# Layer-2 weight sums of a three-layer attention/MLP kernel: five of eight units kept in layer 1's last slot, three moved into layer 2's first tile

### What is the reference?

```python
def reference(q, k, v, moe_w_in, moe_w_out, moe2_w_in, moe2_w_out):   # cut
    a = attn(q, k, v)                # (4, 8, 576, 64): attention over sequences averaged by 4,
                                     # repeated by 4, plus attention over 7 neighbours
    x = a.transpose(0, 2, 1, 3).reshape(2304, 512)
    h = np.maximum(x @ moe_w_in, 0.0)             # layer 1: 512 -> 2048
    x = h * h @ moe_w_out                         #          2048 -> 512
    h = x @ moe2_w_in                             # layer 2: 512 -> 2048
    g = np.maximum(h, 0.0) + np.log1p(np.exp(-np.abs(h)))
    return g @ moe2_w_out                         #          2048 -> 512
```

### Which lines change?

The sums of units 0 to 4 (`EARLY = 5`) are still made in the last slot of layer 1 and go through DRAM. Those of units 5, 6 and 7 are made in layer 2: raw weights are loaded into two new buffers (`st2_a`, `st2_b`), GpSimd sums them (`s2_sums`), ScalarE writes the high parts straight into `w_hi` (`s2_hi`) and GpSimd the low parts into `w_lo` (`s2_lo`). Unit 5 is made in the plain stage, units 6 and 7 in the units k = 2 to 5 of the first tile. The store of unit 0 and the load of raw unit 3 move into slot 6's part of the queue's program, ahead of `load_xp`. GpSimd's sums of x for the next tile each wait for one more unit (`t + 3` for `t + 2`). On VectorE, `sum_u4` of the first unit of tiles 2 to 4 moves ahead of the end of `softplus_err`.

```diff
+        EARLY = 5
+        def s2_sums(pool, u):
+            v = u - EARLY
+            pool.wait_ge(st2_loaded, 32 * (v + 1))
+            a11, a12, a21, a22 = st2_a[:, 0:HF], st2_a[:, HF:DM], st2_b[:, 0:HF], st2_b[:, HF:DM]
+            nc.gpsimd.tensor_tensor(a22, a21, a22, ALU.add).then_inc(st2_summed, 1)
...
+        def s2_hi(a, u):
+            a.wait_ge(st2_summed, 4 * (u - EARLY) + 4)
+            a.wait_ge(g2_free, u + 1)
+            a.wait_ge(wo_stored[u], 32)
+            a.wait_ge(wo_stored[FH + u], 32)
+            for second in range(2):
+                nc.scalar.activation(s_block(w_hi, u, second), s2_source(second), ACT.Copy).then_inc(sh2_ready, 1)
+        def s2_lo(pool, u):
+            for second in range(2):
+                pool.wait_ge(sh2_ready, 2 * (u - EARLY) + second + 1)
+                nc.gpsimd.tensor_tensor(s_block(w_lo, u, second), s2_source(second),
+                                        s_block(w_hi, u, second).bitcast(F32), ALU.subtract).then_inc(s2_ready, 1)
...
+            def load_st2(u):
+                if u > EARLY:
+                    sp.wait_ge(s2_ready, 2 * (u - EARLY))
+                sp.dma_start(st2_a[:], w2[u, :, 0:DM]).then_inc(st2_loaded, 16)
+                sp.dma_start(st2_b[:], w2[FH + u, :, 0:DM]).then_inc(st2_loaded, 16)
...
                     for u in range(RAW):
                         load_st(u)
+                    load_st(RAW)
+                    store_s(0)
                     sp.wait_ge(x_ready, KC * (TILES - 1))
                     sp.wait_ge(ys_stored, 16 * KC * (TILES - 2))
                     load_xp()
-                    load_st(RAW)
...
-                if f == 0:
-                    store_s(0)
-                if f % 2 == 0 and f // 2 + 1 < FH:
+                if f % 2 == 0 and f // 2 + 1 < EARLY:
                     store_s(f // 2 + 1)
-                    if f // 2 + RAW + 1 < FH:
+                    if f // 2 + RAW + 1 < EARLY:
                         load_st(f // 2 + RAW + 1)
...
+            sp.wait_ge(ys_stored, 16 * KC * TILES)
+            load_st2(EARLY)
             for j in range(2):
-                sp.wait_ge(s_stored[j], 16 * (FH // 2))
-            for u in range(FH - 2):
+                sp.wait_ge(s_stored[j], 16 * ((EARLY + 1 - j) // 2))
+            for u in range(EARLY):
                 load_s(u)
...
-            load_s(FH - 2)
-            load_s(FH - 1)
...
+                if k == 2:
+                    load_st2(EARLY + 1)
+                if k == 4:
+                    load_st2(EARLY + 2)
...
-            for u in range(1, FH):
-                if u + 1 < FH:
+            for u in range(1, EARLY):
+                if u + 1 < EARLY:
                     s_sums(pool, u + 1)
                 s_hi(pool, u)
                 s_lo(pool, u)
...
             for i in range(2, TILES2 + 1):
                 for t in range(4):
-                    pool.wait_ge(c22_ready, FH * (i - 2) + t + 2)
+                    pool.wait_ge(c22_ready, FH * (i - 2) + t + 3)
+                    if i == 2 and t in (0, 2):
+                        s2_sums(pool, EARLY + 1 + t // 2)
+                    if i == 2 and t in (1, 3):
+                        s2_lo(pool, EARLY + 1 + t // 2)
                     x2_sum_of(pool, i, t)
...
-                a.wait_ge(s_stored[j], 16 * (FH // 2))
+                a.wait_ge(s_stored[j], 16 * ((EARLY + 1 - j) // 2))
             softplus_parts(0)
...
+                    s2_hi(a, EARLY)
+                elif k in (3, 5):
+                    s2_hi(a, EARLY + k // 2)
...
-                softplus_err(n + 1)
-                if k + 1 < UNITS:
+                first = (k + 1) % FH == 0 and k + 1 < UNITS
+                softplus_err(n + 1, k + 1 if first else None)
+                if k + 1 < UNITS and not first:
                     sum_u4(k + 1)
```

More of the change, by code:

```diff
@@ L151, in build @@
         p5 = sb("p5", [P, HF])
+        st2_b = sb("st2_b", [P, DM])
         RAW = 3
+        EARLY = 5
         st = at("st", staging, [P, RAW, 2 * DM])
@@ L160, in build @@
         xb = sb("xb", [P, 3, 2, 2, HF], F32R)
+        st2_a = sb("st2_a", [P, DM])
         assert used[0] <= attention
@@ L253, in build @@
         s_loaded = [sem(f"s_loaded{u}") for u in range(FH)]
+        st2_loaded = sem("st2_loaded")
+        st2_summed = sem("st2_summed")
+        sh2_ready = sem("sh2_ready")
+        s2_ready = sem("s2_ready")
         x2_loaded = sem("x2_loaded")
@@ L574, in s_lo, with s2_source @@
                                     ALU.subtract).then_inc(sl_ready, 1)
+        def s2_sums(pool, u):
[3 more added lines that the diff above has]
+            nc.gpsimd.tensor_tensor(a22, a21, a22, ALU.add).then_inc(st2_summed, 1)
+            pool.wait_ge(st2_summed, 4 * v + 1)
+            nc.gpsimd.tensor_tensor(a21, a11, a21, ALU.subtract).then_inc(st2_summed, 1)
+            pool.wait_ge(st2_summed, 4 * v + 2)
+            nc.gpsimd.tensor_tensor(a11, a22, a11, ALU.subtract).then_inc(st2_summed, 1)
+            pool.wait_ge(st2_summed, 4 * v + 3)
+            nc.gpsimd.tensor_tensor(a12, a12, a11, ALU.subtract).then_inc(st2_summed, 1)
+        def s2_source(second):
+            return st2_b[:].rearrange("p (a b) -> p a b", a=2) if second else st2_a[:]
+        def s2_hi(a, u):
[10 more added lines that the diff above has]
+                                        s_block(w_hi, u, second).bitcast(F32), ALU.subtract).then_inc(s2_ready, 1)
         def x2_sum_of(pool, i, t):
@@ L1041, in _ @@
                 store_wo(f)
+            sp.wait_ge(ys_stored, 16 * KC * TILES)
+            load_st2(EARLY)
             for j in range(2):
-                sp.wait_ge(s_stored[j], 16 * (FH // 2))
-            for u in range(FH - 2):
+                sp.wait_ge(s_stored[j], 16 * ((EARLY + 1 - j) // 2))
+            for u in range(EARLY):
                 load_s(u)
+            for u in range(EARLY, FH):
+                sp.wait_ge(wo_stored[u], 32)
+                sp.wait_ge(wo_stored[FH + u], 32)
             sp.wait_ge(in_done, FH)
@@ L1176, in _ @@
                 x2_sum_of(pool, 1, t)
-            for b in range(7):
+            for b in range(T3):
                 x2_lo(pool, 1, b)
+            s2_sums(pool, EARLY)
+            for b in range(T3, 7):
+                x2_lo(pool, 1, b)
+            s2_lo(pool, EARLY)
             for i in range(2, TILES2 + 1):
                 for t in range(4):
-                    pool.wait_ge(c22_ready, FH * (i - 2) + t + 2)
+                    pool.wait_ge(c22_ready, FH * (i - 2) + t + 3)
[3 more added lines that the diff above has]
+                        s2_lo(pool, EARLY + 1 + t // 2)
                     x2_sum_of(pool, i, t)
@@ L1644, in _, with softplus_err @@
                 slot(T)
-            def softplus_err(n):
+            def softplus_err(n, between=None):
                 sl = n % 2
@@ L1652, in softplus_err @@
                                                op0=ALU.subtract, op1=ALU.subtract).then_inc(err_chain, 1)
+                if between is not None:
+                    sum_u4(between)
                 dve.wait_ge(err_chain, 2 * n + 2)
@@ L1776, in seg @@
                     if k < FH:
-                        pe.wait_ge(s_loaded[u], 64)
+                        if u < EARLY:
+                            pe.wait_ge(s_loaded[u], 64)
+                        else:
+                            pe.wait_ge(s2_ready, 2 * (u - EARLY) + 2)
                     pe.wait_ge(h2_free, FH + 2 * k - 3 if k >= 2 else (6, 8)[k])
```

### Where does the old version spend its time?

The page is one execution under the profiler, slowest core; times in us unless marked ns, Lnnn a source line. Parts: engine busy times, 40 slices in busy tenths (PEclk is TensorE's granted clock), DMA queues, the critical chain, the costliest instruction groups (busy, mean ns, idle before and its releaser), DMA issues.

```text
span 906.1 us, 16054 instructions
## 1 busy us (share of the span) xinstructions
PE 877.5 (97%) x6259; PEld 817.0 (90%) x6259; DVE 621.1 (69%) x958; ACT 448.4 (49%) x1073; POOL 456.4 (50%) x252
## 2 busy tenths in 40 slices
PE   9999999999999999999997889999999999999997
PEld 7788999999999999999997878888889889988895
DVE  4687767677765776644144697778877877787775
ACT  6565545545545455453555543445543543355442
POOL 8789978787785858856689051103210411040000
PEclk9999999999999999999998999999999999999999
DMA  9753152421314221102399969422522353224222
GB/s 289 255 214 115 44 163 85 137 85 51 103 71 137 85 70 43 44 27 71 100 358 353 393 231 383 163 94 94 186 93 94 107 180 120 105 94 141 93 93 93
DMA packets 40843, 128.14 MB, mean 141 GB/s; under 512 B 4176, under 2 KB 12880, under 8 KB 35648
## 3 DMA queue, kind: packets, MB, share of 16 engines
q1 hardware_dynamic: 40768, 127.12, 40.6%
HBM read 100.89 MB, written 26.21 MB: 140 GB/s over the span
## 4 chain that ended last, share of the span: by engine, by line
PE 74%; DVE 12%; POOL 6%; DMA 3%; issue 2%; ACT 2%; SPq 1%; POOLq 0%; ACTq 0%; DVEq 0%
PE bank L744 19%; PE bank L793 18%; PE bank L1813 15%; PE bank L1766 14%; PE bank L330 2%; DVE sp_err L1651 2%; POOL prod L506 2%; DVE g_lo L1667 2%; DVE sp_err L1655 2%; DMA s_scratch<-s_part 2%; DVE sp_exp L1660 1%; POOL s_part L573 1%; DVE g_hi L1665 1%; PE bank L639 1%; DVE w_lo L822 1%
## 5 line engine op out<-in xcount | busy, mean ns | idle before, releaser
L506 POOL TENSOR_TENSOR prod<-sc,vt 128x1344 f32<-128x1344 f32 x42 | 134.9, 3236 | 58.7 <-DVE sc L494 50.2
L744 PE MATMUL bank<-x_hi,w_hi 128*128 128x288 f32 x508 | 155.5, 306 | 8.8 <-DVE g_lo L782 8.8
L1813 PE MATMUL bank<-wo_ring,g_hi 128*128 128x512 f32 x512 | 160.5, 395 | 1.5 <-DVE g_lo L1667 1.5
L793 PE MATMUL bank<-g_hi,w_hi 128*128 128x288 f32 x512 | 151.9, 297 | 0.0
L793 PE MATMUL bank<-g_hi,w_lo 128*128 128x288 f32 x512 | 151.4, 296 | 0.0
L793 PE MATMUL bank<-g_lo,w_hi 128*128 128x288 f32 x512 | 151.3, 296 | 0.0
L744 PE MATMUL bank<-x_lo,w_hi 128*128 128x288 f32 x508 | 150.9, 297 | 0.0
L744 PE MATMUL bank<-x_hi,w_lo 128*128 128x288 f32 x508 | 150.7, 297 | 0.0
L782 DVE TENSOR_TENSOR g_lo<-bank,g_hi 128x288 fp32r<-128x288 f32 x128 | 58.1, 455 | 127.1 <-ACT g_hi L777 126.8
L460 POOL TENSOR_TENSOR prod<-qt,kt 128x1344 f32<-128x1344 f32 x42 | 130.6, 3122 | 21.2 <-DVE sc L467 17.7
L1343 ACT ACTIVATE sp_abs<-bank 128x512 f32<-128x512 f32 x72 | 42.5, 591 | 174.8 <-DVE bank L1677 155.7
(11 more groups left out here) (145 smaller groups left out, 1975.4 us busy)
## 6 DMA issues: line engine op xcount, KB each, us to landing
wo_ring<-wo_scratch SPq DMA_DIRECT2D x32, 1024.0 KB, 4.8
w_raw<-in_w SPq DMA_DIRECT2D x32, 512.0 KB, 6.6
s_scratch<-s_part SPq DMA_DIRECT2D x8, 1024.0 KB, 5.9
qk<-in_qk_grp SPq DMA_DIRECT2D x12, 576.0 KB, 4.9
kt<-in_k_loc SPq DMA_DIRECT2D x7, 960.0 KB, 5.1
vt<-in_v_loc SPq DMA_DIRECT2D x7, 960.0 KB, 4.8
vg<-in_v_grp SPq DMA_DIRECT2D x16, 320.0 KB, 3.5
x_scratch<-ys SPq DMA_DIRECT2D x32, 144.0 KB, 3.3
```

The costliest lines, as they stand in the source:

```text
L506: nc.gpsimd.tensor_tensor(dst, pb, win, ALU.mult).then_inc(prod_ready[m % 2], 1)
L744: last = nc.tensor.matmul(h_ps[f % 2][:, 0:NT], w[:, f, wc], x[:, T % 2, kc], start=(kc == 0 and i == 0), stop=(kc == KC - 1 and i == 2))
L793: last = nc.tensor.matmul(y_ps[d][:, 0:NT], w[:, f, wc], g[:, f % 2], start=(f == 0 and i == 0), stop=(f == FC - 1 and i == 2))
L1813: last = nc.tensor.matmul(y_ps[m][:], g[:, n % 4, gc], wo_ring[:, k % 2, int(second), lo], start=(u == 0 and c < 2 and j == 0), stop=(u == ...
```

### How long did it take before?

| | before |
|---|---|
| median of 3 runs | 909.92 us (909.32 to 912.96) |
| the profiled execution's own time | 908.16 us |
| its span in the profile | 906.1 us |
| TensorE matmul (PE), busy | 877.5 us, 97% of the span |
| VectorE (DVE), busy | 621.1 us, 69% |
| ScalarE (ACT), busy | 448.4 us, 49% |
| GpSimd (POOL), busy | 456.4 us, 50% |
| mean granted TensorE clock | 0.994 of full speed |
| DMA moved in the span | 128.14 MB, mean 141 GB/s |

### What happened to the run time?

Run time went down by 1.1%.

The kernel takes 900.59 us after the change (median of 4 runs, 899.4 to 904.67), against 909.77 us before (4 runs): the ratio is 0.9892, with a 95% interval of 0.9861 to 0.9924. It is faster by 9.2 us. The profiled execution took 899.4 us, with a span of 897.4 us.

What follows compares the result with a forecast made beforehand. TensorE was taken to bound the kernel, except for stalls around layer 1's end and in the plain stage. Gains of 9 and 2 us less 1 us of cost gave 10 us off 909.9: 900 us, between 894 and 907.

Steps and rivals of the forecast that it cites:

- The ceiling and the stalls: End of layer 1's last slot and plain stage: TensorE's stalls and low clock, about 14 us together, cap the gain.
- What of it is won: Around the end of layer 1: 9 of 14 us won, with VectorE nearly full in the plain stage, some loads late.
- The bytes: Layer 1's last slot: 6 MB less stored and loaded back, alone 17 us of DMA time at 343 GB/s.
- The earlier store: Layer 1's last slot: storing unit 0 earlier removes GpSimd's 9.1 us wait, so ScalarE's 4.7 us wait should vanish too.
- The sum U4: Tile boundaries: making this sum earlier shortens a wait of 4.3 us in three places, winning 2 us.
- The cost in the first tile: First tile: new GpSimd and ScalarE work costs 1 us, as TensorE has no idle time and VectorE slows beside GpSimd.
- The strongest way to the other side: First tile: GpSimd's sums and ScalarE's waits delay six units by 1.5 us each, slot wins only 5 us; about 914 us.

### Why was the prediction right in its total, and wrong in two of its terms?

The main cause of the gain: before the change, layer 2's weight loads stood in SyncE's in-order queue behind stores that waited for GpSimd's sums (21.5 us of such waits in the last slot of layer 1), so weights reached ScalarE, VectorE and TensorE late and TensorE stood still. With three of the eight units taken out of the slot, that wait is 5.7 us, the loads wait for TensorE instead, and the slot takes 50.3 us instead of 58.6. Two weight loads went out for each stored sum, one sum in about 8.4 us, where TensorE takes two in 6.4 us. With the three units taken out and the first store left in its old place the slot was 7.1 us shorter, and the kernel took 899.3 us, although the queue still stood 14.7 us for sums: these waits ended 25 us into the slot and not 45. With only the first store moved the slot was 3.4 us shorter, and the kernel took 907.9 us.

**The ceiling and the stalls: right, but for one link.** The prediction took TensorE's stalls and its low clock around the end of layer 1, some 14 us, as the most that could be won there. The slot and the plain stage became 13.0 us shorter, the clock of 0.71 behind the idle stretch went to 1.00, and ScalarE's wait of 4.7 us for the last store is not in the waits after. The prediction let this wait vanish through the earlier first store, and that was wrong: with only that store moved, ScalarE still waited 5.2 us; with only the three units taken out, the wait was gone.

**What of it is won: mis-sized.** The prediction counted 9 of the 14 us, as VectorE would stay full in the plain stage and loads would stay late. It was 13.0 us. The loads were no longer late at all, as what they had waited for in the queue ended early in the slot. VectorE did stay busy for 92% of the plain stage (93% before), but TensorE stood still there for 0.9 us instead of 5.2: a busy share close to full did not mean that TensorE had to wait.

**The bytes: only a smaller part.** The prediction worked out 17 us of transfer time from 6 MB fewer on DMA engines that were full, and put it down as a reason for the gain. With 4.5 MB of stores put back into the slot, which waited for no sums, the slot was only 1.9 us longer and the plain stage 2.0 us longer. DMA engines at a full busy share, before as after, did not by themselves show that bytes were the limit; who waited for whom in the queue did.

**The earlier store: named, but little of it.** The prediction expected GpSimd's wait of 9.1 us to vanish and it did; with the first store put back the slot was 1.2 us and the plain stage 1.7 us longer in the one trace, that of the slowest of its four executions, and the kernel's median, 899.3 us, was no worse.

**The sum U4: right.** 2 us were expected at three tile boundaries. With this part alone the tiles 2 to 4 were 2.4 us shorter and the kernel took 907.3 us.

**The cost in the first tile: the step that failed.** The prediction put 1 us on the new work of GpSimd and ScalarE there. It cost 5.4 us against the kernel before; with the late sums left out the kernel took 895.0 us, 5.6 us less than with them. The mechanism was named rightly: VectorE runs slower beside GpSimd. With ScalarE's copies left out the time stayed at 900.2 us, so ScalarE's part in it is none that shows. What was mis-sized is how much the two engines meet: a softplus step of 0.69 us that begins under a GpSimd instruction takes up to 1.67 us, VectorE's steps became 8.1 us longer in the first tile, and the next sum U4 came late for TensorE, whose weight loads waited 3.9 us for it there (0.2 us before). Before the change GpSimd's sums of x were released at the same point of the softplus, by the sum C22, but singly: one instruction of 1.29 us fitted in ahead of VectorE's next step and lengthened none. The late low parts put three in a row there, 4.0 and 4.5 us long, and the raw sums run whenever their load lands; each of the two makes up about half of the 8.1 us. That a better moment for them would cost less is argued from this and was not run.

The two wrong sizes nearly cancel: 13.0 - 5.4 + 2.4 = 10.0 us by the stages of the traces, and 9 - 1 + 2 = 10 us in the prediction. That the sum came out right is luck: the gain was 4 us larger and the cost 4.4 us larger than stated.

The strongest way to the other side was that softplus and the sums would be held up by 1.5 us in each of six units, with only 5 us won in the slot. The hold-up came, at 0.6 us a unit in units 2 to 7, under half of the size given; the small gain in the slot did not, as it was 8.3 us.

### What carries over to other kernels?

A wait in an in-order transfer queue delays every transfer that stands behind it, needed or not: look at what the queue itself waits for before counting bytes, and keep loads that feed the critical engine ahead of stores that depend on a slow one. Ask how long such waits go on, not only what they add up to. Work moved to an engine that looks idle is not free when it lengthens the steps of an engine beside it, as GpSimd's did VectorE's here; see what releases the moved work, how much of it runs in a row, and what the other engine does at that moment. Compare the lengths of stages, not clock times, when the start of a stage differs between executions.

### What did the runs show of the hardware?

VectorE's 128x512 float32 steps with both inputs in SBUF took 0.69 us alone and, after the change, up to 1.68 us when they began under a running GpSimd instruction, while the step with one input in a PSUM bank never took more than 0.69 us. In the eight traces all 178 two-input softplus steps that began under a GpSimd instruction ended 0.54 to 0.56 us after it, and all 72 that began ahead of the GpSimd instruction they met kept 0.69 us. That looks like being shut out until the other's end, by order of start, rather than like a shared rate. A step with one input in SBUF (`g_hi<-sp_exp`, 0.43 us alone) also took up to 1.52 us, and all 85 that began under a GpSimd instruction ended 0.28 to 0.29 us after it. The Trainium skill, GPSIMD Engine Reference, section "Key points", says that GpSimd "Shares its SBUF interfaces with VectorE — contention with DVE instructions in a 2-port perf mode or with two SBUF inputs." The traces agree for the steps with two inputs, with the numbers above; no run here shows in which mode the steps with one input ran.

TensorE's granted clock was 0.71 on average, a mix of its two levels of 2.4 and 1.2 GHz, in the 10 us after a window with 3.4 us of idle time before the change, and it stayed at 1.00 in the kernel with the bytes put back, where TensorE stood still for 1.4 us, in two pieces, between 485 and 495 us.
